# Reordering the first tokens and the mixture's first periods in an attention, dense and mixture kernel

### What does this kernel compute?

```python
# attention, in chunks of 64 tokens: q, k, v are 4 x 8 x 576 x 64
scores = scale * np.matmul(q_c, k_c.transpose(0, 1, 2, 4, 3))
scores = scores - np.max(scores, axis=-1, keepdims=True)
attn = np.exp(scores)
attn = attn / (np.sum(attn, axis=-1, keepdims=True) + 1e-09)
x = np.matmul(attn, v_c)            # then 2304 tokens x 512
# dense layer: w_in 512 x 2048, w_out 2048 x 512
r = np.maximum(x @ w_in, 0.0)
x = (s * (r * r) + b) @ w_out
# mixture: 8 experts, w1 512 x 1024, w2 1024 x 512
logits = x @ w_gate
P = np.exp(logits - logits.max())
for _ in range(8):
    P /= P.sum(1, keepdims=True) + 1e-09
    P /= P.sum(0, keepdims=True) + 1e-09
    P *= N / E
for e in range(E):
    out += P[:, e:e + 1] * (np.maximum(x @ w1[e], 0.0) @ w2[e])
```

### What was edited?

Start: on ScalarE and VectorE the splits `split_up(0, 2)` and `split_dn(0, 0)` move behind the splits of the first three blocks; block 3 (`TC`) keeps its scores and exponentials in the start, while its normalisation, turn and copy move into the quarters 4, 7 and 8 of the first dense tile. Late in the dense layer the logits of tile 4 leave (1, 5, 7) for the mixture's first period; those of tile 5 go from behind product 0 to behind product 2 of the second period, in other banks. All of the folds 4 to 7 of the last tile are made in the second period, with mix and low part apart. The loads of the operands of `t` = 1 go ahead of the loads of the next expert's first weight pair.

```diff
@@ sync, expert(e)
                     load_pair_dn(e, 3)
+                for idx in range(PRODUCTS):
+                    load_x(e, 1, idx)
                 if not last:
                     load_pair_up(e + 1, 0)
                     load_pair_dn(e + 1, 0)
-                for idx in range(PRODUCTS):
-                    load_x(e, 1, idx)
@@ sync, before the experts
+            put_out(2, 6)
             load_pair_dn(0, 2)
-            put_out(2, 6)
@@ fold_steps_mixture, logits_tile, logits_banks, attention_stages
-            return ({"c21": 2, "c12": 3}, {"c22": 4, "c21": 5, "c12": 6}, {"p1": 7}, {})[p]
+            return ({"c21": 2, "c12": 3}, {"p1": 4, "c11": 5, "c22": 6, "c12": 7}, {}, {})[p]
-            return {(1, 3, 3): 0, (1, 3, 5): 1, (1, 4, 3): 2, (1, 4, 6): 3, (1, 5, 7): 4}.get((u, t, j))
+            return {(1, 3, 3): 0, (1, 3, 5): 1, (1, 4, 3): 2, (1, 4, 6): 3}.get((u, t, j))
+        def logits_banks(n):
+            return (3, 4) if n == TILES - 1 else (6, 7)
-                    if 0 <= quarter - PITCH * i - late[i] <= 10 and not (at_start and i == 0 and quarter < 9)]
+                    if 0 <= quarter - PITCH * i - late[i] <= 10 and not (at_start and i == 0 and quarter < 4)]
@@ tensor, sums (first tile, pp == 0)
                         if n == 1:
+                            pe.wait_ge(logits_out, TILES - 1)
+                        if n == 2:
+                            pe.wait_ge(gate_taken, TILES - 1)
+                        if n == 4:
                             pe.wait_ge(logits_out, TILES)
-                        if n == 2:
+                        if n == 5:
                             pe.wait_ge(gate_taken, TILES)
@@ tensor, period
                 product(e, t, p, 0, a, True, False)
-                if after_start:
-                    logits(TILES - 1)
+                if at_start:
+                    logits(TILES - 2)
                 between(e, t, p, 0)
...
                 product(e, t, p, 1, bb, True, False)
-                if at_start:
-                    turn_logits(TILES - 2)
-                if after_start:
-                    turn_logits(TILES - 1)
                 between(e, t, p, 1)
                 pe.wait_ge(p1_made, g + 1)
                 product(e, t, p, 2, a, False, True)
+                if at_start:
+                    turn_logits(TILES - 2)
                 between(e, t, p, 2)
+                if after_start:
+                    logits(TILES - 1)
                 pe.wait_ge(u2_made, g + 1)
                 product(e, t, p, 3, bb, False, False)
                 between(e, t, p, 3)
+                if after_start:
+                    turn_logits(TILES - 1)
@@ tensor, start
             first_values(2)
-            pe.wait_ge(x1_ready, 1)
-            turn_probs(TC, TC % 2, attn_banks(TC % 2)[1])
@@ scalar, start
             take_turned(0, 0, attn_banks(0, 0)[1])
-            split_up(0, 2)
             take_turned(1, 1, attn_banks(0, 1)[1])
-            split_dn(0, 0)
             take_outputs(0, 0, attn_banks(0, 0)[0], 0, 0)
+            take_turned(2, 2, attn_banks(0, 2)[1])
             split_block(0)
-            take_turned(2, 2, attn_banks(0, 2)[1])
-            exponentials(TC, TC % 2)
...
             split_block(2)
-            act.wait_ge(pv_done, 2)
-            take_turned(TC, TC % 2, attn_banks(TC % 2)[1])
+            split_up(0, 2)
+            exponentials(TC, TC % 2)
+            split_dn(0, 0)
@@ vector, period (folding: first expert, t == 0, p == 1)
                 if up_due:
                     pair_mix(*up_due)
+                if folding:
+                    fold_mix(2, 4)
...
                 # here: u2
-                if at_start:
-                    take_gate(TILES - 2)
-                if "p1" in folds:
-                    fold(2, folds["p1"])
+                if folding:
+                    fold_lo(2, 4)
...
                 # here: low part of c11
-                if first_expert(e) and t == 0 and p == 1:
-                    take_gate(TILES - 1)
+                if at_start:
+                    take_gate(TILES - 2)
+                if folding:
+                    fold_mix(2, 5)
...
                 # here: u3
-                if up_due:
-                    pair_up_lo(*up_due, 0 if "p1" in folds else 1)
+                if folding:
+                    fold_lo(2, 5)
+                    fold_mix(2, 6)
+                if up_due and not at_start:
+                    pair_up_lo(*up_due, 1)
...
                 # here: c22
-                if up_due and "p1" in folds:
+                if folding:
+                    take_gate(TILES - 1)
+                if at_start:
                     pair_up_lo(*up_due, 1)
-                if "c22" in folds:
-                    fold(2, folds["c22"])
...
                 # here: c21
-                if "c21" in folds:
-                    fold(2, folds["c21"])
+                if at_start:
+                    fold_lo(2, 2)
+                if folding:
+                    fold_lo(2, 6)
+                    fold_mix(2, 7)
...
                 # here: c12
-                if "c12" in folds:
-                    fold(2, folds["c12"])
+                if at_start:
+                    fold_lo(2, 3)
+                if folding:
+                    fold_lo(2, 7)
@@ vector, start
             shift_first(TC, TC % 2, 0)
-            split_up(0, 2)
             split_block(0)
-            normalise(TC, TC % 2)
-            split_dn(0, 0)
             split_block(1)
             split_block(2)
+            split_up(0, 2)
+            split_dn(0, 0)
```

More of the change, by code:

```diff
@@ L654, in logits @@
                     for x in range(2):
-                        last = nc.tensor.matmul(ps[0:2 * E, 6, 0:TILE], wg_parts[:, c, :],
+                        last = nc.tensor.matmul(ps[0:2 * E, logits_banks(n)[0], 0:TILE], wg_parts[:, c, :],
                                                 stage[:, at, x, c % 2 * TILE:(c % 2 + 1) * TILE],
@@ L665, in turn_logits @@
                 for c in range(TC):
-                    last = nc.tensor.transpose(ps[:, 7, c * 2 * E:(c + 1) * 2 * E], lt[:, c * P:(c + 1) * P],
+                    last = nc.tensor.transpose(ps[:, logits_banks(n)[1], c * 2 * E:(c + 1) * 2 * E], lt[:, c * P:(c + 1) * P],
                                                ident[0:2 * E, 0:2 * E])
@@ L974, in take_logits @@
                     act.wait_ge(logits_turned, n)
-                nc.scalar.activation(lt[:, :], ps[0:2 * E, 6, 0:TILE], ACT.Copy).then_inc(logits_out, 1)
+                nc.scalar.activation(lt[:, :], ps[0:2 * E, logits_banks(n)[0], 0:TILE], ACT.Copy).then_inc(logits_out, 1)
             def tile(u, t, c, p):
@@ L1039, in period @@
                 nc.scalar.activation(p1_or_c21[:, :], a, ACT.Copy).then_inc(p1_made, 1)
-                if first_expert(e) and t == 0 and p == 1:
-                    take_logits(TILES - 1)
+                if at_start:
+                    take_logits(TILES - 2)
                 if "p1" in folds:
                     fold_hi(2, folds["p1"])
-                if up_due and "p1" not in folds:
+                if up_due:
                     pair_up_hi(*up_due, 0)
@@ L1049, in period @@
                 nc.scalar.activation(c11(p % 2, 0), a, ACT.Relu).then_inc(block_hi_made, 1)
+                if first_expert(e) and t == 0 and p == 1:
+                    take_logits(TILES - 1)
                 if up_due:
-                    pair_up_hi(*up_due, 0 if "p1" in folds else 1)
+                    pair_up_hi(*up_due, 1)
+                if "c11" in folds:
+                    fold_hi(2, folds["c11"])
                 act.wait_ge(c22_made, g + 1)
                 nc.scalar.activation(c22(0), u3_or_c22[:, :], ACT.Relu).then_inc(block_hi_made, 1)
-                if up_due and "p1" in folds:
-                    pair_up_hi(*up_due, 1)
                 if "c22" in folds:
@@ L1227, in pair_dn_lo, with fold_sources, fold_mix, fold_lo @@
                                         ALU.subtract).then_inc(pair_dn_ready, 1)
-            def fold(kk, step):
-                n = STEPS * kk + step
+            def fold_sources(kk):
                 x = [x2[:, 2 * kk + m // 2, m % 2 * 2:m % 2 * 2 + 2, :].rearrange("p c n -> p (c n)")
                      for m in range(4)]
-                f = [folded[:, m, :] for m in range(2)]
+                return x, [folded[:, m, :] for m in range(2)]
+            def fold_mix(kk, step):
+                x, f = fold_sources(kk)
                 if step > 4:
                     dve.wait_ge(fold_made, 4 * kk + step - 4)
[L1237 to L1240, removed]
+                if step > 5:
+                    dve.wait_ge(fold_ready, STEPS * kk + step - 1)
+                in0, in1, op = {4: (x[2], x[3], ALU.add), 5: (f[0], x[0], ALU.subtract),
+                                6: (x[1], f[1], ALU.subtract), 7: (x[0], x[2], ALU.subtract)}[step]
+                nc.vector.tensor_tensor(f[step % 2], in0, in1, op).then_inc(fold_made, 1)
```

(11 more changed lines are left out.)

### Where does the old version spend its time?

How to read it: one execution, slowest core, us unless ns; L and a number is a source line. 1 busy time by engine, 2 the same in 40 slices (tenths; PEclk the granted TensorE clock), 3 DMA queues, 4 the chain that set the end, 5 groups by cost and what they waited for, 6 DMA issues and landing times.

```text
span 2016.3 us, 26480 instructions
## 1 busy us (share of the span) xinstructions
PE 1983.1 (98%) x11101; PEld 1805.4 (90%) x11101; DVE 1007.7 (50%) x1741; ACT 514.4 (26%) x912; POOL 0.8 (0%) x7
## 2 busy tenths in 40 slices
PE   7999999998899999999999999999999999999999
PEld 6999999998788899889888898899888898899888
DVE  6555454556545654564355445434643554355333
ACT  4333342343211221221122112211221221122111
POOL 0000000000000000000000000000000000000000
PEclk9999999999999999999999999999999999999999
DMA  5111120145223430344313334213431243332440
GB/s 180 62 64 48 43 79 1 70 162 186 94 120 120 152 133 32 108 141 141 110 62 122 120 110 160 79 65 120 152 141 59 73 156 127 110 101 72 141 141 32
DMA packets 60150, 211.18 MB, mean 105 GB/s; under 512 B 6144, under 2 KB 6144, under 8 KB 60032
## 3 DMA queue, kind: packets, MB, share of 16 engines
q1 hardware_dynamic: 60032, 209.49, 30.0%
HBM read 188.24 MB, written 21.23 MB: 104 GB/s over the span
## 4 chain that ended last, share of the span: by engine, by line
PE 94%; DVE 3%; ACT 1%; DMA 1%; issue 1%; SPq 0%; ACTq 0%; DVEq 0%
PE ps L760 39%; PE ps L723 34%; PE ps L617 10%; PE ps L635 9%; PE ps L556 1%; PE ps L577 1%; DVE stage L1244 1%; ACT stage L969 1%; PE ps L655 0%; DVE folded L1240 0%; DMA x<-in_w_out 0%; PE ps L563 0%; DVE relu L1318 0%; DMA xf<-folded_out 0%; DVE w_dn_lo L1226 0%
## 5 line engine op out<-in xcount | busy, mean ns | idle before, releaser
L760 PE MATMUL ps<-w_dn_hi,hid_lo 128*128 128x512 f32 x1008 | 400.9, 398 | 0.0
L760 PE MATMUL ps<-w_dn_lo,hid_hi 128*128 128x512 f32 x1008 | 399.1, 396 | 0.0
L760 PE MATMUL ps<-w_dn_hi,hid_hi 128*128 128x512 f32 x1008 | 393.0, 390 | 1.6 <-DVE gate L1280 1.3
L723 PE MATMUL ps<-xe,w_pair_hi 128*128 128x384 f32 x1536 | 392.6, 336 | 0.6 <-DVE c_even_lo L1366 0.6
L723 PEld LDWEIGHTS ps<-xe,w_pair_hi 128*128 128x128 f32 x1536 | 282.0, 188 | 35.0 <-DVE c_even_lo L1366 1.0
L723 PE MATMUL ps<-xf,w_pair_hi 128*128 128x384 f32 x1152 | 294.4, 336 | 8.2 <-DMA xf<-folded_out 4.6
L723 PE MATMUL ps<-xe,w_pair_lo 128*128 128x384 f32 x768 | 256.7, 334 | 0.0
L723 PEld LDWEIGHTS ps<-xf,w_pair_hi 128*128 128x128 f32 x1152 | 210.9, 188 | 27.5 <-issue 7.2
L760 PEld LDWEIGHTS ps<-w_dn_hi,hid_lo 128*128 128x128 f32 x1008 | 189.2, 188 | 40.5
L760 PEld LDWEIGHTS ps<-w_dn_hi,hid_hi 128*128 128x128 f32 x1008 | 189.9, 188 | 23.0 <-DVE gate L1280 1.6
L760 PEld LDWEIGHTS ps<-w_dn_lo,hid_hi 128*128 128x128 f32 x1008 | 189.4, 188 | 20.6
(11 more groups left out here) (133 smaller groups left out, 2312.2 us busy)
## 6 DMA issues: line engine op xcount, KB each, us to landing
xe<-folded_out SPq DMA_DIRECT2D x96, 768.0 KB, 4.8
xf<-folded_out SPq DMA_DIRECT2D x72, 768.0 KB, 4.8
raw_up<-in_w SPq DMA_DIRECT2D x32, 512.0 KB, 4.3
raw_dn<-in_w SPq DMA_DIRECT2D x32, 512.0 KB, 3.6
folded_out<-stage SPq DMA_DIRECT2D x21, 768.0 KB, 3.3
out<-x_or_acc SPq DMA_DIRECT2D x18, 256.0 KB, 2.0
attention<-in_q SPq DMA_DIRECT2D x17, 256.0 KB, 2.6
attention<-in_k SPq DMA_DIRECT2D x17, 256.0 KB, 3.6
```

What stands on the lines that cost most here:

```text
L723: last = nc.tensor.matmul(bank, w_pair[p][w][:, WEIGHT_OF[idx], c * P:(c + 1) * P], x_of(idx)[:, x, c * TILE:(c + 1) * TILE], start=(begin ...
L760: last = nc.tensor.matmul(ps[:, 2 + kk, :], h[x][:, cols_of], w_dn[w][:, 2 * pp + s_, :], start=(pp == 0 and s_ == 0 and m == 0), stop=(pp ...
```

### How long did it take before?

| | |
|---|---|
| median of three runs | 2017.24 us |
| the profiled execution's own time | 2018.06 us |
| its span in the profile | 2016.3 us |
| TensorE matmuls busy | 1983.1 us (98%) |
| TensorE weight loads busy | 1805.4 us (90%) |
| VectorE busy | 1007.7 us (50%) |
| ScalarE busy | 514.4 us (26%) |
| chain that ended last | TensorE 94%, VectorE 3%, ScalarE 1%, DMA 1%, issue 1% |
| granted clock, mean | 0.996 |

### What was expected?

TensorE was taken to bound the kernel, with only idle and low-clock stretches able to give time. Mixture's first periods -11 us, start 0: 2017.2 - 11 + 0 = 2006 us, 8 times in 10 between 2000 and 2011.

### Did it help?

The edit saved 0.63% of the run time.

The changed kernel takes 2004.16 us (median of four runs, 2003.43 to 2006.98), the kernel before 2017.07 us in the same comparison: a ratio of 0.9937, 95% interval 0.9924 to 0.9949, about 12.7 us faster.

A forecast was written before the change was run, and what follows sets the result against it.

The forecast's parts named there:

- the folds' term: Mixture's first periods: with four late folds in one period, the next period's second product can wait; 1 us more.
- the clock's: Mixture's first periods: of about 3 us lost in two 10 us low-clock stretches (0.86, 0.83), 2.5 us should come back.
- the logits': Mixture's first periods: logits move behind products with ready inputs, so about 5 of 6.0 us of TensorE waits go.
- the start's: Kernel start: first up product about 3.5 us earlier, against TensorE standing about 3.5 us; taken as 0, good case 3 us.
- The operand loads: Second token tile: its first operand load goes ahead of the next expert's weight loads; all 4.6 us of wait go.

### Why was the prediction right, and where two terms were off?

It forecast 2006 us, 11 us less than before, by 11 us in the mixture's first periods and nothing at the start. The kernel took 2004.2 us, 12.7 us less by the ratio. In the traces, whose profiled executions lie 14.3 us apart, the parts were 16.2 us gained in the middle stretch (from the first logits matmul behind 400 us to the first column product of the gates) and 1.6 us lost ahead of it. That the sum came this near is partly luck. Against the traces the folds' term was 3.8 us and the clock's 2.2 us too pessimistic, the logits' 1.3 us and the start's 1.6 us too hopeful.

**The main cause of the gain is idle time of TensorE in the mixture's first periods, with the low-clock stretches behind it.** From 470 to 575 us the matmuls were idle for 15.2 us before and 3.8 us after, 11.5 us less. The rest is the speed of the matmuls. Over the middle stretch the matmuls, 733 records in either trace, were busy for 142.74 us before and 138.01 us after, 4.7 us less. Together these are the 16.2 us. The middle stretch before and then after (stretch and length, the busy times of TensorE's matmuls and weight loads, VectorE, ScalarE and GpSimd, the granted clock, DMA share and GB/s):

```profile
419.80:578.30 158.50, 142.74 (x733) 126.96 (x732) 87.13 (x142) 51.45 (x84) 0.00 (x0) 0.97 0.42 157
```

```profile
421.40:563.70 142.30, 138.01 (x733) 125.54 (x732) 87.20 (x142) 51.11 (x84) 0.00 (x0) 0.99 0.48 175
```

Windows inside it show where the idle time and the low clock lie, for the kernel before and then for the changed one, in the same columns:

```profile
490.00:515.00 25.00, 19.40 (x86) 15.21 (x85) 9.37 (x16) 4.39 (x8) 0.00 (x0) 0.86 0.16 53
515.00:550.00 35.00, 30.95 (x147) 25.44 (x146) 22.18 (x36) 11.96 (x18) 0.00 (x0) 1.00 0.36 135
550.00:575.00 25.00, 20.42 (x94) 17.84 (x93) 9.88 (x21) 3.81 (x7) 0.00 (x0) 0.93 0.60 242
```

```profile
490.00:515.00 25.00, 23.41 (x124) 20.10 (x123) 16.70 (x27) 9.44 (x15) 0.00 (x0) 1.00 0.32 116
515.00:550.00 35.00, 35.00 (x176) 31.01 (x175) 20.88 (x36) 10.17 (x18) 0.00 (x0) 1.00 0.59 210
550.00:575.00 25.00, 25.00 (x126) 22.36 (x125) 14.12 (x32) 4.05 (x9) 0.00 (x0) 1.00 0.21 75
```

The idle time is the length less the first busy time. Of 470 to 490 us the matmuls were busy for 19.00 us before and 17.82 after. Single parts put in alone showed the following. "Matmuls busy" is over the middle stretch of each trace; for the same work it is longer where the clock was lower.

| part put in alone | idle, 470 to 575 us | less than before | matmuls busy | middle stretch | time, ratio to before |
|---|---|---|---|---|---|
| none (before) | 15.2 us | | 142.7 us | 158.5 us | |
| operand loads | 10.7 us | 4.6 us | 140.9 us | 152.1 us | 0.9970 |
| order of the logits | 11.6 us | 3.7 us | 143.0 us | 155.1 us | 0.9978 |
| order of the folds | 12.5 us | 2.8 us | 141.2 us | 154.2 us | 0.9977 |
| logits and folds | 8.3 us | 6.9 us | 139.0 us | 147.8 us | 0.9957 |
| the start | 15.2 us | 0.0 us | 143.3 us | 159.0 us | 1.0008 |
| all | 3.8 us | 11.5 us | 138.0 us | 142.3 us | 0.9937 |

The idle time adds up: 4.6 + 3.7 + 2.8 = 11.1 us against 11.5 with all. The busy time doesn't add up in that way: the three parts took 1.8, -0.3 and 1.5 us off it, 3.0 together, and all of them 4.7; a low-clock stretch may go only when the last wait ahead of it goes. The measured times bear the parts out. By the ratios the operand loads alone gave 6.1 us, logits and folds together 8.7 us, and the start cost 1.6 us; that makes 13.2 us, against 12.7 for the whole change. Logits alone and folds alone gave 4.4 and 4.6 us. These carry intervals of 2 to 3 us either way, and can't tell which of the two reorderings was worth more.

**The operand loads: right.** The prediction gave them the 4.6 us that TensorE waited for the load of `xf`, because the load stood in its queue behind weight loads whose buffer comes free late. With the loads alone put ahead, the wait is gone and the stretch behind it runs at full clock; the middle stretch fell by 6.4 us.

**The logits: right in kind, a little too large.** The prediction let 5 of 6.0 us go (4.7 us for folds ahead of the logits, 1.3 us for the gate reduction). All 6.0 went, but 2.2 us came new: without the logits between the last dense products TensorE reaches the mixture's first product earlier than ScalarE has read the last up product's bank. Net 3.7 us. In the trace of the change VectorE's square of the last chunk but one starts at 480.56 us, behind a weight split that began at 479.42; ScalarE's order has the read of the last up product behind what that square feeds, and TensorE's product starts when this read is done (timeline):

```profile
480.56 0.61 DVE L1341 SCALAR_TENSOR_TENSOR relu<-relu,sv 128x384 f32<-128x384 f32 x1
...
481.73 0.47 ACT L998 ACTIVATE relu<-ps 128x384 f32<-128x384 f32 x1
...
482.30 0.65 PE L727 MATMUL ps<-xf,w_pair_hi 128*128 128x384 f32 x2 [2.18 <-issue]
```

That it waited for this read is inferred from these times and from the program's order; no run took the wait away.

**The folds: wrong.** The step that failed said that all four late folds in one period let "the second product of the next period" wait for the sum behind them, "1 us more". It weighed VectorE's load in the period, and not what stood behind each fold. Before, each of the late folds was a chain without overlap: mix on VectorE, high part on ScalarE, low part on VectorE. VectorE idled about 1 us in the middle, and the sum that TensorE needed next stood behind all of it. This is VectorE before the change (timeline), at the end of the mixture's second period:

```profile
521.18 0.95 DVE L1240 TENSOR_TENSOR folded<-folded,x 128x768 f32<-128x768 f32 x1
523.10 0.96 DVE L1244 TENSOR_TENSOR stage<-folded,stage 128x768 fp32r<-128x768 f32 x1 [0.97 <-ACT stage L969]
523.98 0.55 DVE L1450 TENSOR_TENSOR u_or_c<-ps,u_or_c 128x384 f32<-128x384 f32 x1
```

and the same place after:

```profile
516.79 0.95 DVE L1261 TENSOR_TENSOR stage<-folded,stage 128x768 fp32r<-128x768 f32 x1
517.66 0.95 DVE L1252 TENSOR_TENSOR folded<-x 128x768 f32<-128x768 f32 x1
518.53 0.55 DVE L1481 TENSOR_TENSOR u_or_c<-ps,u_or_c 128x384 f32<-128x384 f32 x1
```

The low part here now starts without a wait for ScalarE, since other work of VectorE stands between a mix and its low part. The wait of the second product for that sum, 1.5 us before, is zero. No run moved the folds with mix and low part left together, so how much the parting gave, and how much the new places, is read from these lines and not shown by a run. With the folds alone reordered, the small waits of that stretch (1.5, 0.6, 0.6, 0.6, 0.3 us) went, and one for the third sum grew from 0.9 in two to 1.6 in one: 2.8 us of idle time less. So the term had the wrong sign, and was off by nearly 4 us: 1 us of cost forecast, 2.8 us gained.

**The clock: right in kind, 4.7 us where 2.5 were forecast.** The prediction counted two windows of 10 us before, at 0.86 (490 to 500 us) and 0.83 (560 to 570), as 3 us lost. The window from 500 to 510 us stood at 0.80 and wasn't counted. In the change all three are at 1.00; a new stretch of 0.83 lies at the 2.2 us wait, from 480 to 490 us. Where the clock was 1.00 throughout, in the whole change with one block's normalisation back in the start, the matmuls of the middle stretch were busy for 136.4 us; by that the clock cost 6.3 us before and 1.6 us after.

**The start: the mechanism was right, the size slightly off.** The prediction set 3.5 us of earlier start against a wait of 3.5 us for the fourth block's probabilities, and took 0. The first dense product came 3.0 us earlier and the wait was 4.47 us, which makes 1.4 us of the 1.6 us lost in these two traces. The wait came out longer because TensorE got to the turn sooner, 4.4 us after its first product (22.58 to 26.99 us) where the prediction had 5.8, read from a trace in which those products ran partly at the lower clock; the probabilities were ready 8.7 us in, where it had 9.2. Of these 8.7 us, 0.86 are ScalarE's wait for a weight to land (before `w_up_hi` at 27.59 us); the normalisation stands behind that weight's split. With the start changed alone TensorE took 5.9 us to the turn, and the wait was 3.49 us. That kernel took 1.0008 of the time before (0.9999 to 1.0017), a loss that is not clear of the noise. With the whole change but the block's normalisation back in the start, the wait was gone, 2.0 us came back one step later as a wait for ScalarE's copy, and the first logits came 1.8 us earlier, which is less than the 3 us that traces of one and the same start differ by. That kernel took 2000.75 us, ratio 0.9916 (0.9902 to 0.9931); 1.6 us of its trace's gain over the change lie in the middle stretch, where the clock was 1.00 at the 2.2 us wait and not 0.83, which this edit doesn't touch. The copy's new wait was only read from the trace, and not taken away.

### What carries over to other kernels?

Price each wait by what stands in front of it in the other engine's fixed order, and ask of each piece of work that is moved what the critical engine will ask for next. By the traces the folds paid because the sum no longer stood behind their round trip, although the period had more of VectorE's work in it. A step that is deferred out of a crowded start has to be due later by as much as its whole chain takes behind the work in front of it, or the earlier start is given back at once. In a queue with one order, put loads whose buffers are already free ahead of loads whose buffers aren't.

### What did the runs show of the hardware?

Five kernels whose start is the same code differed by 3 us at the first logits (the first logits matmul behind 400 us): 419.8, 417.5, 420.6, 420.5 and 418.2 us. The first dense product varied from 24.66 to 25.90 us, and the granted clock from 20 to 30 us with it. The fastest and a slow one, in windows of 10 us with the columns of the windows above, from the kernels with the loads alone changed and with the logits and folds alone:

```profile
20.00:30.00 10.00, 7.12 (x66) 6.64 (x66) 5.99 (x12) 6.08 (x13) 0.00 (x0) 1.00 0.92 308
```

```profile
20.00:30.00 10.00, 8.03 (x74) 7.34 (x70) 4.46 (x9) 5.12 (x10) 0.00 (x0) 0.52 0.79 253
```

At 0.52 TensorE ran nearly all of that time at the lower of its two levels, 1.2 in place of 2.4 GHz; at 1.00 at the higher one throughout. Over the five kernels that have the same start, the clock from 20 to 30 us orders the first logits: 1.00 with 417.5, 0.83 with 418.2, 0.69 with 419.8, 0.57 with 420.5, 0.52 with 420.6. In the Trainium skill, "TensorE: Matmul & The Clock Gate", section "What's actually happening", the point at which the clock rises is called run-variable for one and the same kernel, and its cost small beside a kernel's span; the traces agree, with 3 us of 2000. So in one profile a difference of 1 to 2 us at the start of this kernel need not be a result of the code. That the change's start loses time rests on the wait in both traces that have it (4.47 and 3.49 us), on their first logits, at 421.4 and 422.9 us later than all five, and on the ten runs of the start alone, whose interval just includes 1. How much it loses stays open.

The clock fell behind idle time: the eight logits matmuls of the last token tile, 1.55 us in the change, took 2.72 us in the kernel before, right behind their 3.75 us wait. The length of a wait alone doesn't decide it: the same 2.2 us wait before the mixture's first product had 0.83 behind it in the profile of the whole change, and 1.00 in that of the logits and folds alone.
